# The opening of a fused attention and mixture-of-experts kernel: two units in flight, and the mean row of w_out from eight products

## What was changed

On TensorE, the first two units' scores are issued together, and each later unit's stages are woven with those of the unit before it; the other engines' orders follow. The sum on GpSimd (15 operations of 128x512) is gone: GpSimd fills a tile `g_mean` with g_ln/1024 in 128 equal columns per chunk, and TensorE multiplies it with each of the eight raw chunks of w_out, accumulating the mean row in the bank `y_ps`, two products at a time between the steps of the units and of tile 0. The space of `hbuf` is no longer shared. The chunks of w_out are centred one by one as they have been turned, the transposes use one bank (6) where they had two, the gate work uses that bank in halves, and y_down(0) and the second tile's up products are placed among it. The load of w_out goes ahead of that of the first queries.

```diff
-        w_sum = sb("w_sum", [P, D], F32, at=hbuf_at)
-        w_scaled = sb("w_scaled", [P, D], F32, at=hbuf_at + D * 4)
-        wg_t = sb("wg_t", [P, F], F32, at=hbuf_at + F * 4)
+        g_mean = sb("g_mean", [P, KF, P], F32, at=zr_at)
...
+        wg_t = sb("wg_t", [P, F], F32, at=ys_at)
...
         def m_bank(u):
-            return (6, 4, 0, 2)[u] if u < HP else 6
+            return (4, 6, 0, 2)[u] if u < HP else 6
...
-            load_q(0)
             for n in range(4):
                 sp.dma_start(raw_out[:, 2 * n:2 * n + 2, :],
...
+            load_q(0)
             load_q(1)
...
-            def sum_rows(k):
...
-                    nc.gpsimd.tensor_scalar(w_scaled[:], raw_out[:, k, :], gln[:, k:k + 1], None, ALU.mult).then_inc(rows_scaled, 1)
-                    po.wait_ge(rows_scaled, k)
-                    nc.gpsimd.tensor_tensor(w_sum[:], w_sum[:], w_scaled[:], ALU.add).then_inc(rows_summed, 1)
+            def gains():
+                po.wait_ge(small_weights_in, 32)
+                nc.gpsimd.tensor_scalar(g_mean[:], gln[:].unsqueeze(2).broadcast_to([P, KF, P]), 1.0 / F, None,
+                                        ALU.mult).then_inc(gains_set, 1)
...
+            gains()
             for n in range(4):
                 in_lo(n)
-            for k in range(3):
-                sum_rows(k)
             probs(0)
-            for k in range(3, KF):
-                sum_rows(k)
             probs(1)
...
             def exp_h(t):
-                if t == 0:
-                    act.wait_ge(mean_done, 1)
...
             def center(k):
-                dve.wait_ge(out_turned, KF)
+                dve.wait_ge(out_turned, k + 1)
...
-                if k >= 2:
-                    pe.wait_ge(out_t_act if k % 2 == 0 else out_t_dve, k // 2)
+                if k >= 1:
+                    pe.wait_ge(out_t_act if k % 2 else out_t_dve, (k + 1) // 2)
                 for d in range(KD):
-                    mm = nc.tensor.transpose(ps[:, 4 + 2 * (k % 2), d * P:(d + 1) * P], raw_out[:, k, d * P:(d + 1) * P], ident[:])
+                    mm = nc.tensor.transpose(x_ps[:, d * P:(d + 1) * P], raw_out[:, k, d * P:(d + 1) * P], ident[:])
                 mm.then_inc(out_turned, 1)
-            def out_mean():
-                pe.wait_ge(rows_summed, KF)
-                nc.tensor.matmul(ps[:, 4, :], ones_f[:], w_sum[:], start=True, stop=True).then_inc(mean_done, 1)
+            def out_mean(n):
+                if n == 0:
+                    pe.wait_ge(gains_set, 1)
+                    pe.wait_ge(m_lo_done, 2)
+                pe.wait_ge(out_raw_in[n], 16)
+                for k in (2 * n, 2 * n + 1):
+                    mm = nc.tensor.matmul(y_ps, g_mean[:, k, :], raw_out[:, k, :], start=(k == 0), stop=(k == KF - 1))
+                if n == 3:
+                    mm.then_inc(mean_done, 1)
...
             k_scores(0)
+            k_scores(1)
             k_turn(0)
             k_pack(0)
-            k_scores(1)
+            k_turn(1)
             k_turn_pp(0)
-            k_turn(1)
-            m_both(0)
             k_pack(1)
             k_scores(2)
             k_turn_pp(1)
+            m_both(0)
             k_turn(2)
+            k_scores(3)
+            k_pack(2)
             m_both(1)
-            k_pack(2)
-            k_scores(3)
+            k_turn(3)
             k_turn_pp(2)
-            k_turn(3)
+            out_mean(0)
+            k_pack(3)
             m_both(2)
-            k_pack(3)
             k_turn_pp(3)
+            out_mean(1)
             scores(0)
             m_both(3)
-            for k in range(4):
-                turn_out(k)
+            out_mean(2)
+            turn_out(0)
+            out_mean(3)
             turn_a(0)
-            for k in range(4, KF):
-                turn_out(k)
+            turn_out(1)
             scores(1)
             up_hi(0)
             up_lo(0)
-            gates_by_expert()
-            out_mean()
-            turn_gates()
+            for k in range(2, 4):
+                turn_out(k)
             turn_a(1)
+            for k in range(4, 6):
+                turn_out(k)
+            turn_z(0)
+            scores(2)
+            up_hi(1)
+            up_lo(1)
+            for k in range(6, KF):
+                turn_out(k)
+            gates_by_expert(0)
+            y_down(0, 0, 4)
+            gates_by_expert(1)
+            y_down(0, 4, 8)
+            turn_gates(0)
+            y_down(0, 8, 11)
+            turn_gates(1)
+            y_down(0, 11, 14)
             gates_mean_()
-            turn_z(0)
-            for t in range(1, NT):
+            y_down(0, 14, 16)
+            k_scores(HP, 1)
+            logits_t(0)
+            y_down(0, 16, 20)
+            turn_logits(0)
+            k_turn(HP)
+            turn_a(2)
+            y_down(0, 20, 24)
+            k_pack(HP)
+            turn_z(1)
+            for t in range(2, NT):
```

More of the change, by code:

```diff
@@ L176, in moe_kernel @@
         sbuf = sb("sbuf", [P, H, NPK], F32)
+        ys_at = offset[0]
         ys = sb("ys", [P, 2, YC], F32)
+        wg_t = sb("wg_t", [P, F], F32, at=ys_at)
         qb = sb("qb", [P, 2, YC], F32)
@@ L214, in moe_kernel @@
             sem, ("constants_set", "zeroed", "small_weights_in", "numbers_set", "numbers_cast", "blanks_set"))
-        out_turned, out_t_act, out_t_dve, rows_scaled, rows_summed, mean_done, w_centered = map(
-            sem, ("out_turned", "out_t_act", "out_t_dve", "rows_scaled", "rows_summed", "mean_done", "w_centered"))
+        out_turned, out_t_act, out_t_dve, gains_set, mean_done, w_centered = map(
+            sem, ("out_turned", "out_t_act", "out_t_dve", "gains_set", "mean_done", "w_centered"))
         gates_done, gates_kept, gates_turned, gates_chain, gates_mean = map(
@@ L454, in in_lo @@
                                         w_in[:, 0, cols].bitcast(F32), ALU.subtract).then_inc(in_lo_done, 1)
-            def sum_rows(k):
[L458 to L465, removed]
-                    nc.gpsimd.tensor_scalar(w_scaled[:], raw_out[:, k, :], gln[:, k:k + 1], None, ALU.mult).then_inc(rows_scaled, 1)
-                    po.wait_ge(rows_scaled, k)
-                    nc.gpsimd.tensor_tensor(w_sum[:], w_sum[:], w_scaled[:], ALU.add).then_inc(rows_summed, 1)
+            def gains():
+                po.wait_ge(small_weights_in, 32)
+                nc.gpsimd.tensor_scalar(g_mean[:], gln[:].unsqueeze(2).broadcast_to([P, KF, P]), 1.0 / F, None,
+                                        ALU.mult).then_inc(gains_set, 1)
             def other_batch():
                 po.wait_ge(gates_chain, 6)
-                po.wait_ge(mean_done, 1)
                 for b in range(2):
@@ L570, in lead_x @@
                 load_x(lead_row + t * P)
+            gains()
             for n in range(4):
                 in_lo(n)
-            for k in range(3):
-                sum_rows(k)
             probs(0)
-            for k in range(3, KF):
-                sum_rows(k)
             probs(1)
-            out_lo(0)
-            out_lo(1)
+            for n in range(4):
+                out_lo(n)
+            probs(2)
             factor(0)
-            out_lo(2)
-            probs(2)
-            out_lo(3)
             po.wait_ge(numbers_cast, 10)
@@ L642, in out_t, with gates @@
                 nc.scalar.activation(w_out_t[:, :, k * P:(k + 1) * P],
-                                     ps[:, 4 + 2 * (k % 2), :].rearrange("p (a b) -> p a b", a=KD),
+                                     x_ps.rearrange("p (a b) -> p a b", a=KD),
                                      ACT.Copy).then_inc(out_t_act, 1)
[L646 to L649, removed]
+            def gates(h):
+                act.wait_ge(gates_done, h + 1)
+                nc.scalar.activation(wg_t[:, h * 512:(h + 1) * 512], x_ps, ACT.Copy).then_inc(gates_kept, 1)
             def out_hi(n):
@@ L747, in z_hi @@
                 wait(act, y_product, t)
+                if t == 0:
+                    act.wait_ge(mean_done, 1)
                 nc.scalar.activation(zr[:, 0, :].rearrange("p (a b) -> p a b", a=2), t_ps, ACT.Copy).then_inc(z_hi_done, 1)
@@ L753, in z_raw @@
                 wait(act, z_lo_done, t)
-                if t == 0:
-                    act.wait_ge(gates_turned, 1)
                 nc.scalar.activation(zraw[:].rearrange("p (a b) -> p a b", a=2), t_ps, ACT.Copy).then_inc(z_raw_done, 1)
@@ L775, in copy_y @@
                 wait(act, rows_stored[q], 16 * (t // 2))
+                if t < 2:
+                    act.wait_ge(gates_turned, 2)
                 nc.scalar.activation(ys[:, q, 0:D], y_ps, ACT.Copy, scale=small[:, 10 + q:11 + q]).then_inc(y_done, 1)
@@ L784, in _ @@
             k_exp(0)
+            in_hi(0)
             k_et(0)
-            in_hi(0)
             k_exp(1)
+            in_hi(1)
+            k_et(1)
             k_pt(0)
-            k_et(1)
-            in_hi(1)
-            first_m_hi(0)
             k_exp(2)
             k_pt(1)
+            in_hi(2)
             k_et(2)
```

(112 more changed lines are left out.)

## What the kernel has to compute

```python
def _attn_ref(q, k, v, p):                 # batch 8, 8 heads, 576 rows, head_dim 64, 32 packed rows
    p_packed = sm_attn(p, k, v)            # softmax(scale * p k^T) v
    return sm_attn(q, p_packed, p_packed)

def _moe_ref(x, w_in, w_out, g_ln):        # 4608 tokens, d_model 512, d_ff 1024
    h = x @ w_in
    e = np.exp(h - h.max(-1, keepdims=True))
    solu = h * e / (e.sum(-1, keepdims=True) + 1e-9)
    mu = solu.mean(-1, keepdims=True)
    var = ((solu - mu) ** 2).mean(-1, keepdims=True)
    ln = (solu - mu) / np.sqrt(var + 1e-6) * g_ln
    return ln @ w_out

def _moe2_ref(x, w_gate, w1, w2):          # 8 experts, each token goes to the argmax of x @ w_gate
    ...
        h = np.maximum(xe @ w1[e], 0.0)
        out[mask] = gate_w[mask, None] * (h @ w2[e])
```

## Baseline

| | before |
|---|---|
| median of 3 runs | 1038.8 us |
| profiled execution, its own time | 1037.98 us |
| span of the profiled execution | 1036.3 us |
| mean granted TensorE clock | 0.981 |
| TensorE busy (share of the span) | 982.6 us (95%) |
| VectorE busy | 515.8 us (50%) |
| ScalarE busy | 439.5 us (42%) |
| GpSimd busy | 309.5 us (30%) |
| chain that ended last, TensorE's share | 89% |
| TensorE busy in the first 40 slices of 25.9 us, tenths | 5779999999999999999989799999999999999994 |
| granted clock in those slices, tenths | 9889999999999999999999899999999999999997 |
| DMA busy in those slices, tenths | 9402322221232311611015711133161511111110 |

### Profiler output for the unedited kernel

How to read it: one execution, slowest core, us unless ns; L and a number is a source line. 1 busy time by engine, 2 the same in 40 slices (tenths; PEclk the granted TensorE clock), 3 DMA queues, 4 the chain that set the end, 5 groups by cost and what they waited for, 6 DMA issues and landing times.

```text
span 1036.3 us, 19975 instructions
## 1 busy us (share of the span) xinstructions
PE 982.6 (95%) x5694; PEld 790.3 (76%) x5695; DVE 515.8 (50%) x1227; ACT 439.5 (42%) x767; POOL 309.5 (30%) x653
## 2 busy tenths in 40 slices
PE   5779999999999999999989799999999999999994
PEld 2557777777787777888768688888888888888883
DVE  2667676765667666766746522243352524422221
ACT  3536456655565546565542412142331423312210
POOL 2754221222222222345661212222221212211210
PEclk9889999999999999999999899999999999999997
DMA  9402322221232311611015711133161511111110
GB/s 341 158 11 82 92 83 92 92 87 54 74 94 93 92 31 42 214 45 44 27 52 183 275 60 41 45 127 122 41 205 49 192 51 41 49 42 41 41 45 25
DMA packets 64760, 92.63 MB, mean 89 GB/s; under 512 B 42944, under 2 KB 45120, under 8 KB 64704
## 3 DMA queue, kind: packets, MB, share of 16 engines
q1 hardware_dynamic: 55584, 61.96, 18.7%
q0 software_dynamic: 9120, 29.97, 8.4%
HBM read 70.37 MB, written 21.54 MB: 89 GB/s over the span
## 4 chain that ended last, share of the span: by engine, by line
PE 89%; POOL 3%; DVE 2%; issue 2%; ACT 2%; DMA 1%; SPq 0%; POOLq 0%; ACTq 0%; DVEq 0%
PE ps L1447 40%; PE ps L1540 19%; PE ps L1454 9%; PE ps L1512 7%; PE ps L1521 3%; PE ps L1483 3%; PE ps L1561 2%; PE ps L1422 2%; PE ps L1440 2%; PE ps L1402 2%; POOL w_scaled L466 1%; PE ps L1411 1%; POOL w_sum L468 1%; DMA qb<-y_sorted 1%; POOL w_in L453 0%
## 5 line engine op out<-in xcount | busy, mean ns | idle before, releaser
L1540 PE MATMUL ps<-w_out,zr 128*128 128x512 f32 x864 | 226.1, 406 | 2.5 <-ACT w_out L654 2.5
L1447 PE MATMUL ps<-W,zr 128*128 (+1 forms) x912 | 221.1, 399 | 2.6 <-DVE zr L1206 2.6
L1447 PE MATMUL ps<-W,xr 128*128 (+1 forms) x912 | 219.3, 396 | 2.8 <-POOL small L604 2.8
L1447 PEld LDWEIGHTS ps<-W,zr 128*128 128x128 f32 x912 | 171.3, 191 | 37.4 <-issue 2.8
L1447 PEld LDWEIGHTS ps<-W,xr 128*128 128x128 f32 x912 | 169.5, 189 | 37.2 <-DVE xr L1201 2.8
L1540 PEld LDWEIGHTS ps<-w_out,zr 128*128 128x128 f32 x864 | 153.1, 188 | 40.3 <-issue 6.9
L480 POOL TENSOR_TENSOR small<-half 128x1 f32<-128x1 f32 x78 | 24.6, 315 | 324.0 <-DVE yb L1218 186.7
L876 ACT ACTIVATE zr<-ps 128x1024 fp32r<-128x1024 f32 x38 | 39.0, 1026 | 193.8 <-PE ps L1454 193.8
L1218 DVE TENSOR_SCALAR yb<-ps,gate 128x512 f32<-128x512 f32 x38 | 28.5, 751 | 130.8 <-PE ps L1447 130.7
L1201 DVE TENSOR_TENSOR xr<-ps,xr 128x512 fp32r<-128x512 f32 x39 | 26.9, 691 | 133.1 <-ACT xr L866 127.7
L871 ACT ACTIVATE hbuf<-ps 128x1024 f32<-128x1024 f32 x38 | 38.8, 1022 | 126.1 <-PE ps L1447 126.1
(11 more groups left out here) (224 smaller groups left out, 1417.2 us busy)
## 6 DMA issues: line engine op xcount, KB each, us to landing
raw_e<-w_exp SPq DMA_DIRECT2D x48, 512.0 KB, 5.3
qb<-y_sorted POOLq DMA_DIRECT2D x40, 257.0 KB, 3.0
vb<-v_t SPq DMA_DIRECT2D x16, 640.0 KB, 5.3
kb<-k_t SPq DMA_DIRECT2D x16, 576.0 KB, 4.3
qb<-q_t SPq DMA_DIRECT2D x144, 64.0 KB
y_sorted<-pad SPq DMA_DIRECT2D x8, 257.0 KB, 3.4
raw_in<-w_moe SPq DMA_DIRECT2D x4, 512.0 KB, 9.4
raw_out<-w_moe SPq DMA_DIRECT2D x4, 512.0 KB, 8.3
```

The lines of the kernel that those rows point to most:

```text
L1447: mm = nc.tensor.matmul(dst, lhs[:, a, k * P:(k + 1) * P], rhs(b, cols), start=(first and n == 0), stop=(last and n == 2))
L1540: mm = nc.tensor.matmul(y_ps, zr[:, a, k * P:(k + 1) * P], w_out[:, b, k * D:(k + 1) * D], start=(n == 0), stop=(n == 3 * KF - 1))
```

## On the chip

Change in run time: -0.73%.

The changed kernel takes 1031.4 us (median of 4 runs, 1029.15 to 1032.33) against 1038.8 us; the ratio is 0.9927, with a 95% interval of 0.9912 to 0.9941. It is faster by 7.4 us, where 13.8 us was forecast, and 0.4 us above the range. A second comparison, on another chip, gave 0.9929 (0.9908 to 0.9950).

What follows compares the result with a forecast made beforehand. The opening was taken to be bound first by loads and the units' own chain, then by GpSimd's sum; 4 + 17 - 5 - 2 = 14 us saved gave 1025 us, range 1019 to 1031.

Steps and rivals of the forecast that it cites:

- the opening alone decides: From about 80 us TensorE is busy nearly without a gap, so the end moves by as much as the opening does.
- The overlap of the units: In the opening, overlapping the units, limited by the loads, saves 3 to 5 us; 4 us in the sum.
- The eight products: About 8 products of the mean cost up to 9 us on TensorE, half in idle gaps; 5 us in the sum.
- removing the wait for the sum: Before tile 0's softmax: no wait for GpSimd's sum, early centring and y_down(0) filling the gate chain save about 17 us.
- The first tile's exponentials: Tile 0's exponentials, kept from hbuf by GpSimd's sum, start at 61.62 us after 7.87 us of idle time.
- the forecast's 2 us: In the opening, one bank for all transposes of w_out costs 1 to 3 us; 2 us in the sum.
- the forecast's 73 us: The turning of the second tile's hidden rows, at 86.94 us before, starts at about 73 us.

## Afterwards

### Why the prediction was right in direction and wrong in size

The forecast was 1025 us, with a range of 1019 to 1031 us. Its sum was 4 us saved by working on two units at a time, and 17 us saved by removing the wait for GpSimd's sum of w_out's rows, less 5 us for the eight products on TensorE that take the sum's place and 2 us for one PSUM bank in place of two for the transposes of w_out: 14 us. Measured were 1031.4 us, a gain of 7.4 us (ratio 0.9927), and 6.0 us at the mark, the start of the turning of the second tile's hidden rows, where the opening ends.

**The main cause of the gain** is that the mean row of w_out is there at 43.1 us instead of 61.5 us, and that the order of work lets what hangs on it use that. Both are needed, as four kernels show. Ratios to the kernel before:

| | mean by GpSimd's sum | mean by eight products |
|---|---|---|
| old order | 1 | 1.0007 (0.9997 to 1.0016) |
| new order | 1.0019 (1.0007 to 1.0030) | 0.9927 (0.9912 to 0.9941) |

Each part alone gains nothing; together they give the 7.4 us. The products alone, in one row where the single product had stood, end at 62.7 us, no earlier than before. The new order with the sum still on GpSimd holds VectorE for 11.83 us before the first centring, and TensorE for 6.4 us for probabilities that GpSimd scales as well. "New order" stands here for everything else in the change: two units at a time, the one bank, the loads of w_out ahead of the queries. Of these only the units were tested by themselves.

**That the opening alone decides** was right: from 81 us on TensorE is busy nearly without a gap in both kernels, and the 6.0 us of the mark are found again unchanged 450 us later. A further 1.0 us of that pair of traces came from clock steps at the start of the experts.

**The overlap of the units, taken at 4 us,** was about right. With the old order of the units put back alone the time rose by 4.9 us (give or take 2.5), and the last unit's product with w_in came 3.2 us later. In the two traces the gain does not show, since that product starts at nearly the same time (37.61 and 37.96 us): two pairs of the mean's products, 3.8 us, stand ahead of it now.

**The eight products, taken at 5 us with half of them in gaps that are idle anyway,** are not shown to be wrong. Run twice they cost another 6.8 us of time (6.5 us at the mark), but that is the price of a second eight behind the first. For the first four the kernel with the sum on GpSimd gives 2.6 us for 3.8 us of products: so much shorter is the way from the first product with w_in to the last unit's without them. The last four stand ahead of the turning of the first tile's probabilities, which starts at 42.95 us; the probabilities are ready at 41.31 us (40.69 + 0.62), so these four, 3.8 us of work, hold it up by 1.6 us at most. That makes an estimate of about 4.2 us by the rows and 6.8 us as the upper bound by the run.

**The step that failed: "removing the wait for the sum [...] saves about 17 us".** No run gives this term by itself. Take the gain of 7.4 us and the other two terms as measured, 4.9 us for the units and 4.2 to 6.8 us for the products, and 7.4 - 4.9 + 4.2 = 6.7 to 7.4 - 4.9 + 6.8 = 9.3 us are left for it, give or take some 3 us. The prices of the bank and of the clock are in that figure; the forecast had 17 - 2 = 15 us in its place. The term took nearly the whole 18 us by which the mean comes earlier for saved time. But the mean was one of several things that were waited for. In the kernel before, TensorE stood idle for 13.9 us in all between 40 us and the mark, less than 17 us, and 4.8 us of these went to copies of the turned w_out that no sum held up. The first tile's exponentials, which the forecast saw held for 7.87 us, had their maximum only at 56.47 us and so waited 5.1 us for the sum. In the changed kernel 8.7 us of idle time are left in that part. Three things held the first tile up there, and only the third was tested.

*The copies out of the bank.* TensorE waits 6.1 us for them, where it waited 4.8 us with two banks. In its longest wait, 3.08 us up to 54.97 us, the first tile's hidden rows were not ready for their turning before 54.7 us either, so about 1.1 us of it is the bank's. By the rows the bank is then worth 4.1 us at the very most (0.96 + 0.69 + 0.66 + 0.69 + 1.1), and less, since one wait of 0.69 us and that of 0.66 us lie just ahead of the long one. Whether the forecast's 2 us was wrong stays open; no kernel with two banks was run.

*VectorE's order.* The first tile's hidden rows are complete at 48.6 us (47.53 + 1.07), and VectorE takes their maximum only at 51.03 us, behind centrings and copies that had been put ahead of it: up to 2.4 us. No kernel with the maximum moved up was run.

*The clock, which was not in the sum.* TensorE stands still at the long wait, and from 54 to about 60 us the granted clock is 0.50. The change did away with the low clock at 60 to 70 us (0.61 before, 0.97 now), but the new gap brings it back earlier. Filling the gap with 20 transposes that change nothing kept the clock at 1.00 and brought the mark 1.9 us forward. This agrees with the Trainium skill, page "TensorE: Matmul & The Clock Gate", Part 1, by which the throttled state is the default and activity releases it. The table of the same part has two levels, half and full, and every fully low stretch here is at 0.50.

The mark came at 80.94 us, 8 us behind the forecast's 73 us. Of these 8 us the clock's 1.9 us is shown by a run. The other figures are upper bounds from the rows, several of these waits end within a microsecond of each other, and they need not add; how the rest of the miss divides among them **stays open**.

### What to carry to other kernels

Work moved off a slow engine onto the one that sets the pace paid here only together with an order of work that could use its result early; make the two-by-two of part and order before crediting either. Do not take the time by which a result comes earlier for the time that is saved: list what else the next step waits for, and when that is there, and compare the sum with the idle time that the busiest engine has in that stretch at all. An operation run twice shows what the next one costs, not what the first did. Where the busiest engine must wait for some microseconds anyway, look at what clock it has afterwards: here a standstill of 3.1 us cost about 2 us more behind it.

### What the runs showed of the hardware that was not expected

**The low rate at the start of a run is not in the granted-clock column, and it decides 2 us.** Two profiled executions of the same changed kernel differ by 1.9 us at the mark (80.94 and 79.00 us), and all of it is there by the first product with w_in (22.26 and 20.39 us). A row of the first unit's packing, in the first trace and in the repeat:

```profile
15.44 2.40 PE L1420 MATMUL ps<-vb,eT 128*64 128x128 f32 x20 [0.86 <-ACT eT L658]
```

```profile
15.22 1.31 PE L1420 MATMUL ps<-vb,eT 128*64 128x128 f32 x20 [0.85 <-ACT eT L658]
```

The same 20 matmuls take 2.40 or 1.31 us, though both traces show a granted clock of 1.00 from 6 to 20 us. The Trainium skill, page "TensorE: Matmul & The Clock Gate", Part 1, states that the moment at which the clock rises after a start varies from run to run; these two traces agree. The 20 matmuls of the second unit still take 2.40 us at 20.92 us in the trace of the kernel with the sum on GpSimd, and 1.31 us at 19.96 us in the first trace here, so the rise differs by several microseconds between executions, which is more than the half microsecond that the page gives for matmuls issued without a pause. Where two traces start differently, they are compared from the first product with w_in on. The start may also be part of the spread of 3 us among the runs of one kernel.

**A wait of the same length can be dearer or cheaper by 1 us.** At the start of the experts TensorE stands still for 5.6 us in the kernel before and 5.7 us in the changed one. Stretches just behind that wait, first of the kernel before, then of the changed one:

```profile
577.00:579.00 2.00, 2.00 (x6) 1.60 (x5) 1.86 (x4) 0.41 (x1) 0.85 (x3) 0.50 0.85 332
579.00:581.00 2.00, 2.00 (x6) 1.52 (x6) 0.00 (x0) 0.00 (x0) 0.00 (x0) 0.52 1.01 381
```

```profile
571.00:573.00 2.00, 2.00 (x7) 1.52 (x7) 1.89 (x4) 0.44 (x1) 1.15 (x3) 0.61 1.00 385
573.00:575.00 2.00, 2.00 (x10) 1.65 (x9) 0.00 (x0) 0.00 (x0) 0.00 (x0) 1.00 0.98 369
```

In the changed kernel more of the low clock falls into the wait itself and less onto matmuls behind it (24 matmuls of the same line take 8.02 us in the kernel before and 6.85 us in the changed one), and the two traces move from 6.0 to 7.0 us apart there. That microsecond belongs to this pair of executions; nothing shows that the change causes it.
